# Clustered attention and two MLPs: the first tile's scores, maximum and exponential placed ahead of the last cluster lot

## What was changed

On TensorE, ScalarE and VectorE, the work on tile 0 of turn 0 (its scores, its maximum, its exponential) is taken out of the attention turn. The scores stand before the products of the last cluster lot, the maximum before the last lot's comparison, and the exponential behind the loop over the lots, before the last cast of k_high and the last copy of ties. The transfer of the key cluster rows of head 0 into k_low is issued by ScalarE in place of SyncE, after the ties of the fifth lot, and two of ScalarE's casts change places so that the one for q_parts comes a lot earlier and the one for k_high a lot later.

```diff
--- before.py
+++ after.py
@@ -414,9 +414,9 @@
             sp.dma_start(kq_other[:], kq_first).then_inc(other_loaded, 16)
             for e in range(4, LOTS):
                 load_pairs(e)
-            for j in range(2):
-                for x in range(2):
-                    first_cluster_rows(j, x)
+            first_cluster_rows(0, 0)
+            for x in range(2):
+                first_cluster_rows(1, x)
             for j in range(2):
                 load_v(0, j)
             sp.dma_start(gains_sb[:], gains).then_inc(gains_loaded, 16)
@@ -528,15 +528,6 @@
                 nc.tensor.matmul(first_ps, first_w[x][:], ties_t[e % 2][:], start=True, stop=True
                                  ).then_inc(first_done, 1)
 
-            sims_of(0)
-            tokens_of(0)
-            for e in range(1, LOTS):
-                sims_of(e)
-                ties_of(e - 1)
-                tokens_of(e)
-                first_of(e - 1)
-
-
             def scores_of(it, n):
                 j, i, p = n // QT, n % QT, n % 2
                 if i == 0:
@@ -560,6 +551,16 @@
                     last = nc.tensor.matmul(scores[p][:, c, :], q_high[j][:, q],
                                             k_low[j][0:AUG, c * HALF:(c + 1) * HALF], start=False, stop=True)
                 last.then_inc(scores_done[j], 1)
+
+            sims_of(0)
+            tokens_of(0)
+            for e in range(1, LOTS):
+                if e == LOTS - 1:
+                    scores_of(0, 0)
+                sims_of(e)
+                ties_of(e - 1)
+                tokens_of(e)
+                first_of(e - 1)
 
             def turn(it, n):
                 g = it * STEPS + n
@@ -649,7 +650,7 @@
                         pe.wait_ge(hot_t_done, LOTS)
                     if exists(it, n, TURN_LAG + AHEAD, STEPS) and not (drain and n >= TURN_LAG + AHEAD):
                         turn(*lagged(it, n, TURN_LAG + AHEAD, STEPS))
-                    if not drain:
+                    if not drain and (it > 0 or n > 0):
                         scores_of(it, n)
                     for c, lag in enumerate(HEAD_LAG + AHEAD + c for c in range(3)):
                         if exists(it, n, lag, STEPS) and (n - lag) % CH == CH - 1 and not (drain and n >= lag):
@@ -794,6 +795,10 @@
                 act.wait_ge(q_scaled, 1)
                 nc.scalar.copy(q_parts[0][D:P, :], kq_other[D:P, 1, :]).then_inc(q_cast_done, 1)
 
+            def first_k_rows():
+                act.wait_ge(hot_t_done, 4)
+                act.dma_start(k_low[0][D:AUG, :].bitcast(F32), hot_t[0][1][0:C, :]).then_inc(qk_ready[0], 16)
+
             copy_sims(0)
             for e in range(1, LOTS):
                 copy_sims(e)
@@ -801,13 +806,12 @@
                 if e == 3:
                     first_k_own(0)
                 if e == 4:
+                    first_q_other()
+                if e == 5:
+                    first_k_rows()
                     first_k_other(0)
-                if e == 5:
-                    first_q_other()
                 if e == 6:
                     first_k_own(1)
-            first_k_other(1)
-            copy_ties(LOTS - 1)
 
 
             def up_high(at, u):
@@ -880,6 +884,9 @@
                     if drain and n in GATE_STEPS:
                         gelu(0, GATE_STEPS.index(n))
 
+            exps(0, 0)
+            first_k_other(1)
+            copy_ties(LOTS - 1)
             for it in range(ITS):
                 attention_turn(it)
             attention_turn(ITS, X_STEPS[-1] + 1, drain=True)
@@ -1032,12 +1039,6 @@
                 nc.vector.tensor_scalar(hot_t[b][x][:, c * HALF:(c + 1) * HALF], first_ps, float(x), -FAR if x else 1.0,
                                         ALU.is_ge, ALU.mult).then_inc(hot_t_done, 1)
 
-            compare(0)
-            for e in range(1, LOTS):
-                compare(e)
-                choose(e - 1)
-
-
             def gated(at, u):
                 n = at * 2 + u
                 dve.wait_ge(tanh_done, n + 1)
@@ -1054,6 +1055,13 @@
                                         negate=True).then_inc(max_done, 1)
 
 
+            compare(0)
+            for e in range(1, LOTS):
+                if e == LOTS - 1:
+                    row_max(0, 0)
+                compare(e)
+                choose(e - 1)
+
             def guarded_sum(it, n):
                 pair = slice(n % NP, n % NP + 2)
                 for p in range(2):
```

## What the kernel has to compute

```python
# q, k, v: (2, 8, 768, 64); 16 centroids of 64 for each head
q_assign = argmax(normed(q) @ normed(centroids).T)      # cluster of each query
k_assign = argmax(normed(k) @ normed(centroids).T)      # cluster of each key
scores = where(q_assign == k_assign, (q @ k.T) / 8, -1e9)
attn = softmax(scores)                                  # rows of 768
x = (attn @ v) as (1536, 512)                           # tokens x (heads * 64)
h = x @ w_in                                            # 2048 wide
x = (h * sigmoid(1.702 * h)) @ w_out                    # 512 wide
h = x @ w_in2                                           # 1024 wide
out = layernorm(h * softmax(h)) * g @ w_out2            # (1536, 512)
```

## Where the time went without the edit

| | before |
|---|---|
| time, median of 3 | 642.61 us |
| profiled execution | 644.12 us |
| its span | 642.4 us |
| mean granted TensorE clock | 0.995 |
| TensorE busy | 627.5 us, 98% |
| VectorE busy | 463.4 us, 72% |
| ScalarE busy | 349.6 us, 54% |
| GpSimd busy | 449.4 us, 70% |

### Its profile

How to read it: one execution, slowest core, us unless ns; L and a number is a source line. 1 busy time by engine, 2 the same in 40 slices (tenths; PEclk the granted TensorE clock), 3 DMA queues, 4 the chain that set the end, 5 groups by cost and what they waited for, 6 DMA issues and landing times.

```text
span 642.4 us, 10286 instructions
## 1 busy us (share of the span) xinstructions
PE 627.5 (98%) x3269; PEld 533.6 (83%) x3269; DVE 463.4 (72%) x796; ACT 349.6 (54%) x698; POOL 449.4 (70%) x519
## 2 busy tenths in 40 slices
PE   7899999999999999999999999999999999999998
PEld 4489999999999988888878888788888888888876
DVE  3689999999999975655545766854656578778660
ACT  2688998989999974333334343353332244453341
POOL 3688889898898785767667777756766776857000
PEclk9979999999999999999999999999999999999999
DMA  8846464654644702323332333322330000000001
GB/s 310 285 124 161 105 164 101 161 143 107 161 124 95 232 8 64 96 96 98 98 99 98 98 98 98 98 85 93 88 98 28 2 1 17 34 17 17 35 33 50
DMA packets 26136, 62.94 MB, mean 98 GB/s; under 512 B 3696, under 2 KB 9840, under 8 KB 26096
## 3 DMA queue, kind: packets, MB, share of 16 engines
q1 hardware_dynamic: 24368, 59.30, 32.2%
q10 hardware_dynamic: 1728, 3.15, 1.3%
HBM read 46.51 MB, written 4.72 MB: 80 GB/s over the span
## 4 chain that ended last, share of the span: by engine, by line
PE 56%; POOL 20%; issue 12%; DVE 6%; DMA 2%; ACT 2%; SPq 1%; POOLq 0%; ACTq 0%; DVEq 0%
PE banks L588 11%; PE banks L573 9%; POOL upl L1417 7%; POOL downl L1428 6%; PE banks L556 5%; PE banks L560 5%; POOL downh L1426 3%; PE banks L603 3%; PE banks L605 3%; PE banks L604 3%; DMA pair_t<-k_t 2%; PE banks L739 2%; PE banks L738 2%; PE banks L737 2%; PE banks L618 2%
## 5 line engine op out<-in xcount | busy, mean ns | idle before, releaser
L1444 POOL TENSOR_SCALAR probs<-probs,row_inv 128x768 f32<-128x768 f32 x96 | 87.5, 912 | 27.9 <-DVE row_inv L1067 27.0
L1073 DVE TENSOR_TENSOR probs_tl<-banks,probs_th 128x384 fp32r<-128x384 f32 x192 | 97.4, 548 | 7.2 <-ACT probs_th L854 5.6
L854 ACT CAST probs_th<-banks 128x384 fp32r<-128x384 f32 x192 | 82.8, 482 | 19.7 <-PE banks L573 17.3
L1053 DVE TENSOR_REDUCE neg_max<-banks 128x1 f32<-128x768 f32 x96 | 90.9, 947 | 2.6 <-PE banks L560 2.5
L843 ACT ACTIVATE probs<-banks,neg_max 128x768 f32<-128x768 f32 x96 | 88.1, 917 | 3.3 <-DVE neg_max L1053 2.9
L1047 DVE TENSOR_TENSOR gl<-gate,gh 128x512 fp32r<-128x512 f32 x48 | 41.5, 864 | 61.9 <-ACT gh L828 61.9
L573 PE MATMUL banks<-ident,probs 128*128 128x128 f32 x576 | 79.7, 275 | 0.0
L1428 POOL TENSOR_TENSOR downl<-gelu_raw,downh 128x512 fp32r<-128x512 f32 x48 | 75.5, 1572 | 4.0
L1417 POOL TENSOR_TENSOR upl<-gelu_raw,uph 128x512 fp32r<-128x512 f32 x48 | 71.1, 1481 | 7.2 <-ACT uph L816 6.8
L618 PE MATMUL banks<-gh,downh 128*128 128x512 f32 x192 | 74.9, 390 | 0.6 <-POOL downl L1428 0.6
L603 PE MATMUL banks<-xh,uph 128*128 (+1 forms) x192 | 74.9, 390 | 0.0
(11 more groups left out here) (166 smaller groups left out, 1382.4 us busy)
## 6 DMA issues: line engine op xcount, KB each, us to landing
gelu_raw<-w_gelu SPq DMA_DIRECT2D x48, 512.0 KB, 3.5
ln_raw<-w_ln SPq DMA_DIRECT2D x8, 512.0 KB, 4.1
pair_t<-q_t SPq DMA_DIRECT2D x4, 768.0 KB, 9.1
pair_t<-k_t SPq DMA_DIRECT2D x4, 768.0 KB, 11.6
v_raw<-v_r SPq DMA_DIRECT2D x16, 192.0 KB, 2.4
out<-gelu_raw ACTq DMA_DIRECT2D x12, 256.0 KB, 2.0
kq_raw<-k_t SPq DMA_DIRECT2D x14, 192.0 KB, 3.5
kq_raw<-q_t SPq DMA_DIRECT2D x14, 192.0 KB, 3.5
```

The source lines that it names most:

```text
L1053: nc.vector.tensor_reduce(out=neg_max[:, col], in_=scores[n % 2], op=ALU.max, axis=mybir.AxisListType.XY, negate=True).then_inc(max_done, 1)
L1073: nc.vector.tensor_tensor(probs_tl[half % 2][at], pt_bank(n, c).rearrange("p (t s) -> p t s", t=CH), probs_th[half % 2][at].bitcast(F32), ...
```

## Timing with the edit

The kernel now needs 0.58% more time.

The changed kernel took 646.48 us, the median of 6 runs (645.12 to 648.33), against 642.64 us for the kernel before in the same comparison: a ratio of 1.0058, with a 95% interval of 1.0046 to 1.0071. It is 3.8 us slower, where 0.7 us faster was forecast.

What follows compares the result with a forecast made beforehand. The prediction took a start-up chain of TensorE, VectorE and ScalarE through two score buffers, plus idle TensorE before it, as the bound. 642.6 - 0.6 = 642.0 us, near 640.5 with less clock dip; predicted 641.9, range 640.2 to 643.0.

Steps and rivals of the forecast that it cites:

- most likely no change: Whole kernel: a time within 0.2% of the kernel before, chance 0.60; faster by over 0.2% 0.30, slower 0.10.
- The landing of the key rows: Start-up: head 0's key rows, sent from ScalarE's queue, land at an estimated 23.5 us; scores run from about 23.7 to 24.7.
- The idle slot: TensorE before the last lot's products: 1.06 us of waiting for the last keys, loaded only at 24.6 us.
- What the scores had cost where they stood: First tile's scores on TensorE: 0.51 and 0.52 us of matmuls, at 26.83 before, moved into idle time.
- The second tile's maximum still ends near 30.1: VectorE at the attention's start: second tile's scores stay behind the last cluster transposes, so its maximum ends as late as before.
- The first maximum and exponential: First tile, start-up: maximum ends about 25.9 us and exponential about 27.5, ahead of the last comparison, freeing the third tile.
- the even tiles: TensorE's attention chain: 0.6 us gained for these tiles, counted within 0.6 us together with the odd ones.
- the odd ones: TensorE's attention chain: 0.2 us gained for the odd tiles, counted within 0.6 us together with the even ones.
- The clock: Granted TensorE clock, 0.50 at 34 to 36 us: fewer gaps might save 1 to 2 us more, giving near 640.5.
- the way to the slow side: Start-up: late rows make TensorE wait before the last lot's products, the clock dip comes earlier or lasts longer; 644.0 us.

## Review

### Why the prediction was wrong

It forecast 641.9 us and most likely no change; 646.48 us was measured, slower by 0.58% (interval 0.46 to 0.71%). The main cause: the first tile's scores were put in front of the last cluster lot before their key rows had landed, so TensorE, which runs its program in order, stood still for 1.48 us in one profile and 2.49 in another, and the second tile's scores were late by 1.6 and 3.0 us. In the profile after, it waits 2.49 us for the transfer into k_low and reaches the second tile's scores at 31.18 us instead of 28.19. In the slower runs a longer stretch of low clock came on top of it. A run shows the cause: with every operand of these scores moved early (head 0's key rows then hold other numbers, so only its time counts) the changed order took 643.23 us, on a chip where the kernel before took 642.41 and the changed kernel 645.72. So 2.5 of 3.3 us go with the late operands.

- **The landing of the key rows** was the step that failed most. The prediction estimated 23.5 us for the transfer on ScalarE's queue, with no row behind it, and saw the scores run from 23.7 to 24.7. The landing measured 24.8 us in one profile and 26.1 in another. The trace of the kernel before already had the warning. The 4.5 us that the prediction took for the key rows was the median of both heads' transfers; head 0's took 4.9 us from 20.19, to 25.1 us, half a microsecond behind the keys that TensorE was waiting for. In that kernel's second profile they landed at 24.6, again half a microsecond behind those keys. With the transfer put back on SyncE in its old order it landed at 24.4 us and the kernel took 644.21 us. With it left on ScalarE, but SyncE's later transfers held back until the rows were there, it landed at 24.0 us and the kernel took 644.02. So the other queue was no faster lane. In the profile after, the 48 KB were under way beside the rest of the pair loads and the transfers that SyncE could now issue sooner, in a stretch where the DMA engines were occupied all the time (share 1.12) and moved 117 GB/s. How much of the delay comes from that is open: beside the same transfers the landing took 4.3 to 5.7 us in five profiles, held apart from them 4.0 in one.
- **The idle slot** was read from one profile, which took 644.12 us where the kernel's median is 642.6. There TensorE waited 1.06 us for the last keys. In a second profile of the same kernel it waited 0.42 us, and with only the rows' transfer given to ScalarE, not at all. In the three other variants that left the scores in their place it waited 0.44, 0.61 and not at all. So in no other profile was the slot as long.
- **What the scores had cost where they stood.** The prediction moved 1.03 us of scores into the idle slot, as if they had cost time where they stood. They had been free: they ran while the last lot's tiles went through copy, transposes and comparison and TensorE had nothing else. With every operand of the scores there in time the kernel still took 643.23 us, 0.8 us more than before (0.3 us among the runs at a mean clock of 0.999 or 1.000): the last lot's ties now wait 0.90 us for VectorE instead of 0.19, and the second tile's scores are behind them.
- **"The second tile's maximum still ends near 30.1"** fell with it. That tile stands behind the last lot, the prediction said so itself, but it took the last lot's start as fixed. It moved from 24.64 to 27.03 us.
- **The first maximum and exponential** did come earlier relative to the last lot, and the third tile's scores no longer waited for the first exponential. The sum had 0.6 us of gain for the even tiles, 0.2 for the odd ones and 0.6 for both together, and does not say how these fit. No gain of that kind was seen, since the second tile set the pace from a later start.
- **The clock** was named as the uncertain part and as the way to the slow side (644.0 us), and that way was the right one, with too small a price. In the profile after, the granted clock is 0.50, the 1.2 GHz level, from 28 to 45 us, after TensorE had been idle for 2.49 us; before, it was at that level from about 32 to 39 us, after gaps of 0.8 and 1.1 us. The other profile of the changed kernel shows that a wait need not do this: after 1.48 us of it the clock stayed at 1.00 until about 34 us and was low for about 7 us, as in the kernel before. In the changed kernel, runs with a mean clock of 0.994 or 0.995 took 644.7 to 646.0 us and the run at 0.986 648.3. With TensorE kept busy by transposes of the identity in the wait and in the gaps behind it, the clock stayed at 1.00 and the changed kernel took 643.75 us, 2.0 to 2.7 less than unfilled (645.72 and 646.48 in two comparisons); the 16 of these transposes that fill the gaps took 1.0 us off the kernel before. The Trainium skill's page "TensorE: Matmul & The Clock Gate" says under "Part 1: The HAM clock gate" that low activity lowers the clock to half and sustained activity restores it; the traces agree, 0.50 in the profile after from 1.9 us behind the wait of 2.49 us, and 1.00 with the filling.

The sum, an estimate from runs on several chips: 1.4 to 2.1 us for the late rows and the displaced chain together, which is what the changed kernel is slower than the kernel before when both have the filling transposes and run at a mean clock of 0.999 or 1.000. The displaced chain alone is 0.3 to 0.8 us of that. The other 1.7 to 2.4 us of the 3.8 are put down to the low clock, which the slower runs have for longer. How the loss divides between single runs stays open: the rows' landing and the length of the low clock both differ from run to run (1.48 and 2.49 us of wait in two profiles), and what sets the landing in a given run was not tried.

### What to carry to other kernels

Before work is moved ahead of a wait, ask when the last of its operands lands, semaphore by semaphore, in the order in which the new program issues the transfers; on an engine that runs in order, an operand that is late holds everything behind it, not only the work that needs it. Ask also what the work costs where it stands: work that runs while the engine waits for others is free, and moving it can only pay if the chain that it then delays is not the one that sets the pace. A gap that is to be filled has to be seen in more than one profile, and a profile that is slower than the kernel's median is the wrong one to plan by.

### What was unexpected of the hardware

- TensorE came to the lower clock without any long pause: in the kernel before it worked 1.44 us from 28 to 30 us and 1.75 us from 30 to 32 us, with pauses of 1.1 us at most, and then ran at 0.50 for about 7 us. Sixteen transposes that compute nothing (2.4 us of work) in these gaps kept the mean clock at 0.999 or 1.000 in all 22 runs and made the kernel 0.1 to 0.2% faster.
- One and the same 768 KB load, issued at about 9 us in every variant, landed 14.6 to 15.7 us after its issue in the 13 profiles. A start-up that hangs on the last load moves by 1.1 us from profile to profile.
- Transfers of 48 KB, issued at about 15 us into full queues, took 5.6 to 9.2 us to land. Those issued at 20 to 21.5 us, near the end of the loads, took 3.2 to 5.7 us, and those held back to a free moment 2.1 us.
